# One product for K S and Q S, with K and Q side by side, in a chunked delta-rule attention before two expert layers

## What was changed

K and Q of a head lie side by side in one stationary operand of 64 columns, so K S and Q S are one product: 32 matmuls in array tiles of 64 rows by 64 columns, with a result over two PSUM banks. For odd j the order is Q then K, and P U is added to the Q rows of that result by tiles off the diagonal. The residual and the copy of Y work on both banks, 768 columns instead of 384. `outputs` keeps only P U and stands at the end of its own chunk; the next `of_state` waits until Y has been copied out. `gram` is issued in two halves, one before `add_to_state` and one after `outputs`. `logits` and `turn_rows` move from the end of a chunk to between `of_state` and `solve`. Heads are grouped otherwise, so that Y leaves in strips of 384 bytes, where it left in strips of 192.

```diff
             def of_state(c):
                 if c:
                     pe.wait_ge(s_copied, c)
+                    pe.wait_ge(y_out, c)
...
                 for u in range(G):
                     for j in range(HQ):
-                        m = pe.matmul(ks_bank[rows(j), cols(u)], KQ[turned(j), c % NQ, j // 2, u, 0:C], S_sb[turned(j), c % 2, j // 2, u],
-                                      start=True, stop=True, tile_position=(j % 2 * 64, j * C))
-                m.then_inc(ks_mm, 1)
+                        m = pe.matmul(kqs_bank[half(j), j % 2, cols(u)], KQ[turned(j), c % NQ, j // 2, u], S_sb[turned(j), c % 2, j // 2, u],
+                                      start=u == 0, stop=True, tile_position=(j % 2 * 64, j // 2 * 64), skip_group_check=True)
+                m.then_inc(kqs_mm, 1)
...
             def outputs(c):
                 pe.wait_ge(u_copied, c + 1)
                 pe.wait_ge(p_masked, c + 1)
-                if c:
-                    pe.wait_ge(y_out, c)
                 for u in range(G):
                     for j in range(HQ):
-                        pe.matmul(y_bank[rows(j), cols(u)], KQ[turned(j), c % NQ, j // 2, u, C:], S_sb[turned(j), c % 2, j // 2, u],
-                                  start=u == 0, stop=False, tile_position=(j % 2 * 64, j * C), skip_group_check=True)
-                for u in range(G):
-                    for j in range(HQ):
-                        m = pe.matmul(y_bank[rows(j), cols(u)], P_sb[rows(j), c % NQ, u], U_sb[rows(j), u], start=False, stop=u == G - 1,
-                                      tile_position=(j * C, j * C), skip_group_check=True)
+                        m = pe.matmul(kqs_bank[rows(j ^ 1), j % 2, cols(u)], P_sb[rows(j), c % NQ, u], U_sb[rows(j), u], start=False, stop=u == G - 1,
+                                      tile_position=(j * C, (j ^ 1) * C), skip_group_check=True)
...
             for c in range(NC):
                 ahead = c + LEAD < NC
                 of_state(c)
-                if c:
-                    outputs(c - 1)
-                solve(c)
-                if ahead:
-                    gram(c + LEAD)
-                if c + 1 < NC:
-                    add_to_state(c)
                 if c >= 3:
                     logits(c - 3)
                 if c >= 2:
                     turn_rows(c - 2)
-            outputs(NC - 1)
+                solve(c)
+                if ahead:
+                    gram(c + LEAD, slice(0, G // 2))
+                if c + 1 < NC:
+                    add_to_state(c)
+                outputs(c)
+                if ahead:
+                    gram(c + LEAD, slice(G // 2, G))
...
-                act.copy(Y_sb[:, c % 2].rearrange("p u d -> p (u d)"), y_bank[:, 0:G * D]).then_inc(y_out, 1)
+                act.copy(Y_sb[:, c % 2].rearrange("p w u d -> p w (u d)"), state_out(kqs_bank)).then_inc(y_out, 1)
...
-                    act.dma_start(x_v[j, c * C:(c + 1) * C], Y_sb[rows(j), c % 2]).then_inc(x_store[c % 2], 16)
+                    act.dma_start(x_v[j, c * C:(c + 1) * C], Y_sb[rows(j ^ 1), c % 2, j % 2].rearrange("t (b g) d -> t b (g d)", b=B)).then_inc(x_store[c % 2], 16)
...
                 copy_u(c)
-                for i in todo[0:1] if len(todo) == 2 else []:
+                for i in todo[0:1]:
                     convert(i, 1)
-                if c:
-                    take_y(c - 1)
                 if c % IB == 0 and n < NI:
                     norm_sqrt(n)
                 if c + 1 < NC:
                     copy_s(c)
-                if c:
-                    store_y(c - 1)
-                for i in todo[-1:]:
-                    convert(i, len(todo) % 2)
-                for i in todo[1:2]:
-                    convert(i, 1)
+                take_y(c)
+                store_y(c)
                 if c >= 2:
                     copy_rows(c - 2)
+                for i in todo[1:2]:
+                    convert(i, 0)
+                    convert(i, 1)
...
-                dve.tensor_tensor(X_sb[:].rearrange("p u d -> p (u d)"), nV[:, c % 2].rearrange("p u d -> p (u d)"),
-                                  ks_bank[:, 0:G * D], ALU.subtract).then_inc(x_done, 1)
+                dve.tensor_tensor(X_sb[:].rearrange("p w u d -> p w (u d)"),
+                                  nV[:, c % 2].rearrange("p u d -> p (u d)").unsqueeze(1).to_broadcast([P, 2, G * D]),
+                                  state_out(kqs_bank), ALU.subtract).then_inc(x_done, 1)
```

More of the change, by code:

```diff
@@ L59, in build @@
         sb = lambda name, shape, dt=F32: ctx.enter_context(nc.sbuf_tensor(name, shape, dt))
-        bank = [ctx.enter_context(nc.psum_tensor(f"bank{i}", [P, 512], F32)) for i in range(6)]
-        s_bank = ctx.enter_context(nc.psum_tensor("s_bank", [P, 2, 512], F32))
-        bank += [s_bank[:, 0], s_bank[:, 1]]
+        psum = lambda name, shape: ctx.enter_context(nc.psum_tensor(name, shape, F32))
+        gram_bank = [psum("bank0", [P, 512]), psum("bank1", [P, 512])]
+        kqs_bank = psum("kqs_bank", [P, 2, 512])
+        u_bank, turn_bank = psum("bank4", [P, 512]), psum("bank5", [P, 512])
+        s_bank = psum("s_bank", [P, 2, 512])
+        bank = [*gram_bank, kqs_bank[:, 0], kqs_bank[:, 1], u_bank, turn_bank, s_bank[:, 0], s_bank[:, 1]]
         gate = sb("gate", [P, NT])
@@ L94, in build @@
             nV = sba("nV", [P, 2, G, D])
-            X_sb = sba("X_sb", [P, G, D])
+            X_sb = sba("X_sb", [P, 2, G, D])
             U_sb = sba("U_sb", [P, G, D])
             S_sb = sba("S_sb", [P, 2, 2, G, D])
-            Y_sb = sba("Y_sb", [P, 2, G, D])
+            Y_sb = sba("Y_sb", [P, 2, 2, G, D])
             wg = sba("wg", [P, KD, E])
@@ L168, in build @@
         nv_ready = sem("nv_ready")
-        ks_mm, x_done = sem("ks_mm"), sem("x_done")
+        kqs_mm, x_done = sem("kqs_mm"), sem("x_done")
         u_mm, u_copied = sem("u_mm"), sem("u_copied")
@@ L216, in build @@
         cols = lambda u: slice(u * D, (u + 1) * D)
-        gram_bank, ks_bank, u_bank, y_bank = bank[0:2], bank[2], bank[3], bank[4]
-        turn_bank = bank[5]
+        k_first = lambda j: j % 2 == 0
+        half = lambda j: slice(j // 2 * 64, j // 2 * 64 + 64)
+        k_of = lambda j: slice(0, C) if k_first(j) else slice(C, 2 * C)
+        state_out = lambda t: t[:, :, 0:G * D]
         kq_rows = kq.rearrange("c r d m -> r d c m")
-        x_v = x_dram.rearrange("(s b) m -> s (b m)", b=B).rearrange("s (g j d) -> j s g d", j=HQ, d=D)
+        x_v = x_dram.rearrange("(s b) (j e) -> j s b e", b=B, j=HQ)
         w16_v = w16_dram.rearrange("(e p) h s m -> e h p s m", p=P)
@@ L352, in _, with gram @@
         def _(pe):
[L353 to L357, removed]
-                for u in range(G):
+            def gram(c, part=slice(0, G)):
+                if part.start == 0:
+                    pe.wait_ge(kq_load[c % NQ], 32 * (c // NQ + 1))
+                    if c >= 2:
+                        pe.wait_ge(a_copied, c - 1)
+                        pe.wait_ge(p_masked, c - 1)
+                for u in range(G)[part]:
                     for j in range(HQ):
                         kq_t = KQ[turned(j), c % NQ, j // 2, u]
-                        m = pe.matmul(gram_bank[c % 2][rows(j), u * 2 * C:(u + 1) * 2 * C], kq_t[:, 0:C], kq_t, start=True, stop=True,
+                        by_kq = kq_t.rearrange("p (w t) -> p w t", w=2)
+                        out_ = gram_bank[c % 2][rows(j), u * 2 * C:(u + 1) * 2 * C].rearrange("p (w t) -> p w t", w=2)
+                        m = pe.matmul(out_, kq_t[:, k_of(j)], by_kq if k_first(j) else by_kq[:, ::-1], start=True, stop=True,
                                       tile_position=(j % 2 * 64, j * C))
-                m.then_inc(gram_mm, 1)
+                if part.stop == G:
+                    m.then_inc(gram_mm, 1)
             def of_state(c):
@@ L383, in solve @@
                     for j in range(HQ):
-                        m = pe.matmul(u_bank[rows(j), cols(u)], Tt[rows(j), c // IB % 2, c % IB * G + u], X_sb[rows(j), u], start=True, stop=True,
+                        m = pe.matmul(u_bank[rows(j), cols(u)], Tt[rows(j), c // IB % 2, c % IB * G + u], X_sb[rows(j), j % 2, u], start=True, stop=True,
                                       tile_position=(j * C, j * C))
@@ L639, in _ @@
                     copy_s(c)
-                if c:
-                    store_y(c - 1)
-                for i in todo[-1:]:
-                    convert(i, len(todo) % 2)
-                for i in todo[1:2]:
-                    convert(i, 1)
+                take_y(c)
+                store_y(c)
                 if c >= 2:
                     copy_rows(c - 2)
-            take_y(NC - 1)
-            store_y(NC - 1)
+                for i in todo[1:2]:
+                    convert(i, 0)
+                    convert(i, 1)
             copy_rows(NT - 2)
@@ L825, in residual @@
             def residual(c):
-                dve.wait_ge(ks_mm, c + 1)
+                dve.wait_ge(kqs_mm, c + 1)
```

(17 more changed lines are left out.)

## The program it belongs to

```python
def _attn_ref(q, k, v, beta):                      # q, k, v: 4 x 8 x 768 x 48, f32
    k_n = k / (np.linalg.norm(k, axis=-1, keepdims=True) + 1e-06)
    state = np.zeros((B, H, D, D))
    for t in range(S):
        kt, vt, bt = (k_n[:, :, t], v[:, :, t], beta[:, :, t, None])
        y[:, :, t] = np.einsum('bhd,bhde->bhe', q[:, :, t], state)
        v_old = np.einsum('bhde,bhd->bhe', state, kt)
        state = state + bt[:, :, :, None] * np.einsum('bhd,bhe->bhde', kt, vt - v_old)
    return y

def reference(...):
    x = attn_out.transpose(0, 2, 1, 3).reshape(B * S, H * D)   # 3072 x 384
    x = _moe_ref(x)      # each row to the one of 8 experts with the largest logit: 384 -> 1024 -> relu -> 384, scaled
    return _moe2_ref(x)  # 384 -> 2048 -> silu -> 384
```

## Baseline

| | before |
|---|---|
| time, median of three | 1077.78 us |
| the profiled execution: its time, its span | 1072.64 us, 1070.9 us |
| PE busy | 911.5 us (85%), 14555 instructions |
| DVE busy | 490.3 us (46%) |
| ACT busy | 319.6 us (30%) |
| chain that ended last | PE 71%, DVE 9%, DMA 8%, issue 7%, SPq 3%, ACT 2% |

### Profiler output for the unedited kernel

The page is one execution under the profiler, slowest core; times in us unless marked ns, Lnnn a source line. Parts: engine busy times, 40 slices in busy tenths (PEclk is TensorE's granted clock), DMA queues, the critical chain, the costliest instruction groups (busy, mean ns, idle before and its releaser), DMA issues.

```text
span 1070.9 us, 33266 instructions
## 1 busy us (share of the span) xinstructions
PE 911.5 (85%) x14555; PEld 650.3 (61%) x14555; DVE 490.3 (46%) x1022; ACT 319.6 (30%) x560; POOL 62.4 (6%) x78
## 2 busy tenths in 40 slices
PE   4277778777777639999999999699999999999998
PEld 4176667666666628777777788344645546465564
DVE  3997777777774161222222222366243351623400
ACT  1213232233333212322332222355243241513300
POOL 1000000000000011101110100410000100000000
PEclk9976555566566559999999999899999999999999
DMA  9858878686759655878886570310010100000000
GB/s 211 207 160 228 250 204 250 179 251 179 224 169 282 197 185 192 318 288 289 315 310 202 207 251 24 96 30 1 19 41 8 52 1 23 8 16 15 8 23 30
DMA packets 121808, 159.17 MB, mean 149 GB/s; under 512 B 36976, under 2 KB 96368, under 8 KB 121280
## 3 DMA queue, kind: packets, MB, share of 16 engines
q1 hardware_dynamic: 86560, 129.12, 38.5%
q10 hardware_dynamic: 31584, 17.11, 5.9%
q0 software_dynamic: 3520, 10.82, 3.6%
HBM read 163.49 MB, written 40.70 MB: 191 GB/s over the span
## 4 chain that ended last, share of the span: by engine, by line
PE 71%; DVE 9%; DMA 8%; issue 7%; SPq 3%; ACT 2%; ACTq 0%; POOL 0%; DVEq 0%
PE bank L537 18%; PE s_bank L552 12%; PE s_bank L506 10%; PE bank L495 7%; PE bank L552 6%; DMA W<-w_parts 4%; PE bank L373 3%; PE bank L361 2%; PE s_bank L395 2%; PE bank L429 2%; PE bank L406 2%; PE bank L410 2%; PE bank L384 2%; DVE prod L799 2%; DVE T_inst L802 2%
## 5 line engine op out<-in xcount | busy, mean ns | idle before, releaser
L537 PE MATMUL bank<-xT,WI 128*128 128x512 f16 x864 | 189.8, 381 | 1.1 <-DVE xT L1006 1.1
L537 PEld LDWEIGHTS bank<-xT,WI 128*128 128x128 f16 x864 | 83.7, 98 | 104.7 <-DVE g L1015 4.6
L506 PE MATMUL s_bank<-W,hT 128*128 128x384 f16 x744 | 126.0, 326 | 10.3 <-DVE hT L989 8.6
L495 PE MATMUL bank<-xsT,W 128*128 128x128 f16 x2232 | 131.3, 220 | 2.6 <-issue 2.2
L495 PEld LDWEIGHTS bank<-xsT,W 128*128 128x128 f16 x2232 | 128.5, 99 | 3.8 <-issue 2.6
L552 PE MATMUL s_bank<-WO,gT 128*128 128x384 f16 x768 | 126.9, 326 | 0.0
L506 PEld LDWEIGHTS s_bank<-W,hT 128*128 128x128 f16 x744 | 71.1, 98 | 56.2 <-issue 8.9
L552 PEld LDWEIGHTS s_bank<-WO,gT 128*128 128x128 f16 x768 | 75.1, 98 | 49.0
L1017 DVE TENSOR_TENSOR gT<-g,gT 128x512 f16<-128x512 f32 x96 | 66.4, 692 | 65.7 <-ACT gT L717 65.7
L717 ACT CAST gT<-g 128x512 f16<-128x512 f32 x96 | 59.3, 618 | 83.2 <-DVE g L1015 83.2
L1015 DVE TENSOR_TENSOR g<-bank,sig 128x512 f32<-128x512 f32 x96 | 65.6, 683 | 32.6 <-ACT sig L713 32.6
(11 more groups left out here) (134 smaller groups left out, 869.2 us busy)
## 6 DMA issues: line engine op xcount, KB each, us to landing
W<-w_parts SPq DMA_DIRECT2D x248, 384.0 KB
stage<-in_w SPq DMA_DIRECT2D x128, 192.0 KB, 3.8
w_parts<-parts SPq DMA_DIRECT2D x128, 192.0 KB, 3.5
KQ<-in_kq SPq DMA_DIRECT2D x48, 192.0 KB, 5.6
KV<-in_kv SPq DMA_DIRECT2D x24, 384.0 KB, 6.0
y_sorted<-ys ACTq DMA_DIRECT2D x31, 192.0 KB, 4.4
x_rows<-Y_sb ACTq DMA_DIRECT2D x96, 48.0 KB, 3.6
x_homes<-x_rows SPq DMA_DIRECT2D x24, 192.0 KB, 4.5
```

The costliest lines, as they stand in the source:

```text
L495: m = pe.matmul(b[:, f_ * P:(f_ + 1) * P], w1h(j % NW, pw)[:, kd, fi * P:(fi + 1) * P], xsT[:, j % 2, px, kd * P:(kd + 1) * P], start=(kd ...
L506: m = pe.matmul(b[:, 0:DM], hT[:, j % 2, ph, fi * P:(fi + 1) * P], w2h(j % NW, pw)[:, fi, :], start=(fi == 0 and t == 0), stop=(fi == KF - ...
L537: m = pe.matmul(bank[2 + t % 3][:], wi(pw)[:, kd, fi * P:(fi + 1) * P], xT[:, n % 2, px, kd], start=(kd == 0 and i == 0), stop=(kd == KD - ...
```

## Timing with the edit

The edit cost 3.9% of the run time.

The changed kernel takes 1116.14 us (median of four, 1114.49 to 1119.18) beside 1077.26 us for the kernel before. The medians differ by 39 us, or 3.6%; the ratio estimated from the runs, which is not the quotient of the medians, is 1.0389, 95% interval 1.0349 to 1.0430. The whole loss lies in the attention stage: from the last residual to the end of the span it is 712.1 us, where it was 714.8.

What follows compares the result with a forecast made beforehand. It took the attention stage's two-chunk loop through the row loads as the bound: 18 chunks at +1.2 us give +22 us, the other chunks save 8 to 10, so +12 on 1077.8: 1090 us, range 1045 to 1110.

Steps and rivals of the forecast that it cites:

- this mechanism: Attention stage: turn_rows moves before solve while its rows land no earlier, 23.1 us after K S; about 7.3 us of work follows.
- The first term: Some 18 attention chunks: a two-chunk loop of 28.5 to 29 us, 14.4 us a chunk against 13.2, +22 us in all.
- The second term: First chunks and last four of the attention stage, which have no elimination: together they save 8 to 10 us.
- The wider residual: Each attention chunk: the residual grows from 0.55 to perhaps 0.95 us and hides behind logits and turn_rows.
- the whole Q S pass: Each attention chunk: the separate Q S product of 64 instructions goes away, saving 1.50 us of TensorE.
- The "issue" stalls: TensorE in each attention chunk: about a sixth of the stalls goes with the Q S product, near 0.4 us.
- The other side: Attention stage: rows mostly landed before turn_rows asks, 11.3 us a chunk, kernel about 1037 us; chance of over 1% faster 0.25.

## Afterwards

### Why the forecast had the direction right and the size too small

**The main cause.** The change is slower because the transposes of the token rows were moved ahead of `solve`, where TensorE, which takes its work in order, stands still in about every second chunk until they have landed. Its wait for them in 60 to 330 us grew from 5.0 to 73.7 us. With the transposes alone put back to the end of the chunk the changed kernel took 1052.7 us, where it takes 1116.1; with them left where they are and only the row loads issued one chunk's weight work earlier it took 1050.2 us. And the kernel before with only the transposes and the logits moved took 1129.5 us beside 1069.5. The forecast had named this mechanism, and said slower: 1090 us, with 1045 to 1110 as its range. The 1116.1 us lie outside. The way was right, and two terms of its sum were mis-sized.

The Trainium skill says why a wait there holds up the rest: in "TensorE: Matmul & The Clock Gate", section "Step-by-step: what each phase is for", matmuls stay in program order, and only weight loads are pulled ahead. The trace agrees: X was ready at 316.5 us, and `solve` started at 324.75, only after transposes that have nothing to do with it.

**The steps that failed.** The forecast added up two terms: 18 chunks that go from 13.2 to 14.4 us each, +22 us, and the first chunks and the last four, which have no elimination, with a saving of 8 to 10 us. This gave +12 us. The traces show both terms off, by about 17 us each. The 18 chunks are taken here as those from the second residual to the twentieth, with the last four behind them:

| part of the attention stage | before | after | difference | forecast |
|---|---|---|---|---|
| to the second residual | 62.5 us | 60.3 us | -2.2 us | in the last row |
| 18 chunks, to the twentieth residual | 245.6 us | 285.0 us | +39.5 us | +22 us |
| last four chunks, to the last residual | 48.1 us | 58.6 us | +10.5 us | in the last row |
| first and last chunks together | | | +8.3 us | -8 to -10 us |

With the 2.7 us that were gained behind the last residual, the differences make up the 45.1 us between the two profiled spans.

**The first term: the length of the loop.** The forecast took one stretch of the trace before the change, 30.4 to 31 us for two chunks, called it one of the longer ones, and discounted it to 28.5 to 29, or 14.4 us a chunk. After the change the chunks mostly come in pairs, one of 11 to 14 us and one of 17 to 21 (from one residual to the next). Numbered from 0, the seven chunks of odd number from 7 to 19 each wait for their rows behind a chunk that waits little or not at all, and the parts, read from start to start, are:

| part of a pair | forecast | measured, mean |
|---|---|---|
| residual of one chunk to the transposes before `solve` of the next (VectorE's work, SyncE's issues, landing) | about 20 us | 22.0 us |
| those transposes to the residual of the chunk behind | 8.8 us | 9.6 us |
| pair | 28.5 to 29 us | 31.6 us |

The "about 20" is what the forecast's sum leaves for that part (28.9 less 7.3 and less 1.5 of K S). The stretch that it had read, 21.6 us from residual to landing, was not a long one: the seven went from 21.2 to 23.5 us. So the discount had nothing to stand on. A second slip made up for a part of this: the forecast set its loop against 13.2 us, the mean over all 23 chunks before, but the 18 chunks in question took 13.6 us before. They went from 13.6 to 15.8 us, 2.2 us more each, where 1.2 had been forecast. The loop also begins early: the third chunk already waits 11.56 us for its rows.

**The second term: the chunks outside.** They were to save, and they lost. In the last four the transposes still wait (5.1 us at 354.0 us and 3.5 at 380.9), `logits` waits 0.9 to 2.7 us a chunk for a copy that stands behind the four stores of Y on ScalarE, and K S waits 1.0 us a chunk for the copy of Y. Neither of these last two waits was in the forecast. All of TensorE's waits and stalls there sum to 24.2 us, where they had been 13.4. Nor did its work get shorter: it was busy for 34.4 us beside 34.6, with 1060 matmul records beside 1331. The granted clock of the stretch was 0.53 beside 0.61; what that cost was not tested.

**What held, and what was mis-sized in the saving.** The wider residual took 0.95 us, as forecast, and hid: in 60 to 330 us TensorE waited for it once, 1.6 us. The saving is real once the wait is mostly gone: the kernel is 1.6% faster than before with the transposes put back. But the forecast took off the whole Q S pass of 1.50 us. The joint product takes 1.96 us where K S alone took 1.51, so the net saving is 1.05 us a chunk: a weight load of 48 rows by 64 columns takes 223 ns in the median beside 168 ns by 32. The same section of the Trainium skill says that the load's time scales with the column count; the trace agrees in direction, by less than in proportion. The "issue" stalls were to fall by a sixth; in 60 to 330 us they fell from 58.2 us to 22.3 with the transposes put back, more than that.

**The other side.** The forecast's strongest way to be wrong, rows that are there when they are asked for, would have given 1037 us. Early loads made just this condition and gave 1050.2 us; with the copy of the transposed rows moved ahead of the stores of Y as well it was 1039.1 us. That time comes close, but the step does not: it is 32.6 us below its own runs of before (1071.7 us), where the forecast's other side was 41 below, and the residuals stand 12.0 us apart, not 11.3, in a profiled execution that was 8.8 us slower than the median. What is shown is that the change as made had a second wait, of `logits` behind the stores of Y, and that moving the copy was worth about 1.2%.

### What to carry to other kernels

On an engine that works in program order, work that hangs on a long round trip belongs behind everything that the next link of the recurrence needs, or its load has to be started earlier; moving it half a chunk forward to fill a short gap (a residual of 0.95 us here) can put the whole trip into the loop. When such a loop spans two iterations, write down its parts, take their mean over several stretches of the trace, and set it against the same chunks before the change, not against the mean of all. A loop discounted without a row gave 14.4 us where 15.8 were measured. The iterations outside the loop need rows too: here a saving of 8 to 10 us was put down for them, and they lost 8.3. And with each reorder on one engine look at the queues of those that feed it: here a copy stood behind four DMA issues that take 2.5 to 3.7 us together.

### What the runs showed of the hardware

Two things had not been expected. A weight load of 48 rows took 168 ns with 32 columns and 223 with 64 (f32, medians over the stage), so twice the columns cost a third more. The shape alone does not give the time: loads of 128 rows by 128 columns took 333 ns in `logits` and 226 in the transposes of the same stage.

And the "issue" stalls of TensorE do not go in proportion to its instructions. In 60 to 330 us:

| kernel | matmuls | "issue" stalls | waits for other engines and DMA |
|---|---|---|---|
| before | 7551 | 58.2 us | 8.8 us |
| the change, early loads and the copy ahead of the stores | 6854 | 39.2 us | 24.7 us |
| the change, early loads | 6818 | 30.8 us | 34.5 us |
| the change, transposes put back | 6707 | 22.3 us | 35.8 us |
| before, transposes and logits moved | 6388 | 30.8 us | 67.1 us |
| the change | 5386 | 14.6 us | 97.4 us |

Between 6707 and 6854 matmuls the stalls go from 22.3 to 39.2 us. Mostly they are smaller where TensorE waits longer for others; that such waits cover the stalls would fit, but it was not tested by itself, and the fifth row does not fall in line.
